# A dense stage over groups of 512 tokens, its second matrix two blocks behind the first, on one Trainium2 core

### What is the reference?

```
def _moe2_ref(x, w_in, w_out):            # x: 2304 x 512, w_in: 512 x 2048, w_out: 2048 x 512
    h = x @ w_in
    g = np.where(h >= 1, h, np.where(h <= -1, 0.0, (h + 1) ** 2 / 4.0))
    return g @ w_out
```

### Which lines change?

The dense stage takes one group of 256 tokens and then four of 512. In a wide group the second matrix of block f-2 follows the first matrix of block f, and four output tiles accumulate in four banks (4 to 7) over all 16 blocks; the activation of 8 blocks is held as a ring. The transposes of the next rows go into the banks of the first matrix. y_a for tiles from 2 on, and o_out, lie in the raw buffer `stage`, so the gathers of tiles 2 on come after the last part of w_out. The transposes of tiles 2 to 5 come within the second tile of the first group. Loops over groups are written out. The core of the diff (the fences show added and common lines, and removed ones only where they tell what was there):

```diff
-    GROUPS = N // GT
     TPG = GT // P
+    BIG, BT, BIGS = 512, 4, (N - GT) // 512
...
+            zT_h = sb("zT_h", [P, KD, BIG], F32R)
+            zT_l = sb("zT_l", [P, KD, BIG], F32R)
+            y_b = sb("y_b", [P, 2, D])
+
+        with ExitStack() as s5:
+            sb = sb_in(s5)
+            sb("below", [P, 2 * 2 * GT + 2 * FC * GT + KD * BIG])
+            y_a0 = sb("y_a0", [P, TPG, D])
+
+        z0T_h, z0T_l = (zT_h[:].rearrange("p k n -> p (k n)")[:, KD * GT * a:KD * GT * a + KD * GT].rearrange(
+            "p (k n) -> p k n", k=KD) for a in range(2))
+        g_ring_h, g_ring_l = (a[:].rearrange("p f n -> p (f n)").rearrange("p (f n) -> p f n", n=BIG)
+                              for a in (gT_h, gT_l))
+        y_a, o_out = (stage[:, a].rearrange("p (t d) -> p t d", d=D) for a in range(2))
...
-        H2_ps, Z_ps, O_ps = banks[0:4], banks[4:6], banks[6:8]
+        H2_ps, O_ps = banks[0:4], banks[4:8]
...
+        def wide_bank(f):
+            return H2_ps[(2 + f) % 4]
+
+        def wide_z_bank(v):
+            return H2_ps[(2 + v) % 4]
...
+            for t in range(NT):
+                sp.wait_ge(o_copied, t + 1)
+                for h in range(2):
+                    at = Q * (t // 2) + S * (2 * (t % 2) + h)
+                    sp.dma_start(out[at:at + Q], o_out[Q * h:Q * h + Q, o_slot(t)]).then_inc(o_stored[o_slot(t)], 16)
...
-            def next_pairs(t):
-                pool.wait_ge(zTp_done, t - TPG + 1)
-                gather_pairs(t)
-
-            for t in range(TPG, 2 * TPG):
-                next_pairs(t)
             pool.wait_ge(y_done, TILES + 1)
             first_parts("out", E + 1, 1)
             last_parts(E + 1, 1)
-            for t in range(2 * TPG, NT):
-                next_pairs(t)
+            for t in range(TPG, NT):
+                pool.wait_ge(mixed, t - 1)
+                if t >= TPG + BT:
+                    pool.wait_ge(zTp_done, t - BT + 1)
+                gather_pairs(t)
...
+                def high_f(f):
+                    if f >= 8:
+                        act.wait_ge(g_used, (FC - 1) * (g - 1) + f - 7)
+                    elif f == 0:
+                        act.wait_ge(o_done, tiles_before(g))
+                    high_g(n + f, wide_bank(f), g_ring_h[:, f % 8])
...
+                for f in range(FC):
+                    ramp_square(n + f, wide_bank(f))
                     if f:
+                        high_f(f - 1)
+                high_f(FC - 1)
+                if g < BIGS:
+                    next_z(g + 1)
+                for u in range(BT):
+                    copy_out(tiles_before(g) + u, g - 1 + (1 if u < TPG else 0))
...
+                low_pair(FP - 1)
+                for v in range(BT):
+                    mix(TPG + v)
+                next_z(1)
...
+                for f in range(FC):
+                    bound(n + f, wide_bank(f))
                     if f:
+                        low_f(f - 1)
+                    if g < BIGS and f >= 4 and f % 3 == 1:
+                        mix(tiles_before(g + 1) + (f - 4) // 3)
+                low_f(FC - 1)
+                if g < BIGS:
+                    next_z(g + 1)
...
+            def transpose_z(t, bank, entry):
                 pe.wait_ge(mixed, t + 1)
+                if entry is not None:
+                    pe.wait_ge(gl_ready, entry + 1)
                 for a in range(KD):
+                    mm = nc.tensor.transpose(bank[:, P * a:P * a + P], y_rows(t)[:, P * a:P * a + P], ident[:])
                 mm.then_inc(zTp_done, 1)
...
+            def dense_in(here, f, z_high, z_low):
+                for k in range(KD):
+                    cols = slice(FF2 * k + P * f, FF2 * k + P * f + P)
+                    high, low = Wh[:, 0, cols], Wl[:, 0, cols]
+                    nc.tensor.matmul(here, high, z_high[:, k], start=(k == 0), stop=False)
+                    nc.tensor.matmul(here, high, z_low[:, k], start=False, stop=False)
+                    mm = nc.tensor.matmul(here, low, z_high[:, k], start=False, stop=(k == KD - 1))
+                return mm
+
+            def dense_out(bank, k, g_high, g_low):
+                cols = slice(D * k, D * k + D)
+                nc.tensor.matmul(bank[:], g_high, Wh[:, 1, cols], start=(k == 0), stop=False)
+                nc.tensor.matmul(bank[:], g_high, Wl[:, 1, cols], start=False, stop=False)
+                return nc.tensor.matmul(bank[:], g_low, Wh[:, 1, cols], start=False, stop=(k == FC - 1))
...
                         if u == 0:
+                            if k % (FC // 4) == 0:
+                                pe.wait_ge(w_ready, 4 * E + 5 + k // (FC // 4))
+                            pe.wait_ge(gl_ready, k // 2 + 1)
+                        elif k >= 4 and k % 3 == 1:
+                            t = TPG + (k - 4) // 3
+                            transpose_z(t, first_z_bank(t), FP - 6 + t)
+                        mm = dense_out(O_ps[u], k, gT_h[:, k, rows], gT_l[:, k, rows])
...
+            def wide_group(g):
+                n = pairs_before(g)
+
+                def first(f):
+                    if f >= 4:
+                        pe.wait_ge(gl_ready, n + f - 3)
+                    dense_in(wide_bank(f)[:], f, zT_h, zT_l).then_inc(h2_done, 1)
+
+                def second(f):
+                    pe.wait_ge(gl_ready, n + f + 1)
+                    for u in range(BT):
+                        if f == 0:
+                            if g > 1 or u < TPG:
+                                pe.wait_ge(o_copied, tiles_before(g) - (BT if g > 1 else TPG) + u + 1)
+                            elif u == 3:
+                                pe.wait_ge(y_copied, TILES)
+                        mm = dense_out(O_ps[u], f, g_ring_h[:, f % 8, P * u:P * u + P], g_ring_l[:, f % 8, P * u:P * u + P])
+                        if f == FC - 1:
+                            mm.then_inc(o_done, 1)
+                    if f < FC - 1:
+                        mm.then_inc(g_used, 1)
+
+                def next_z(v):
+                    if g < BIGS:
+                        transpose_z(tiles_before(g + 1) + v, wide_z_bank(v), n + FC - 4 + v)
+
+                pe.wait_ge(zl_ready, tiles_before(g) + BT)
+                for f in range(FC):
+                    first(f)
+                    if f == FC - 1:
+                        next_z(0)
+                        next_z(1)
+                    if f >= 2:
+                        second(f - 2)
+                next_z(2)
+                second(FC - 2)
+                next_z(3)
+                second(FC - 1)
+
+            for t in range(TPG):
+                transpose_z(t, first_z_bank(t), None)
+            keep_busy(banks[6], 6)
             pe.wait_ge(w_ready, 4 * E + 4)
+            first_group()
+            for g in range(1, BIGS + 1):
+                wide_group(g)
 
...
```

More of the change, by code:

```diff
@@ L203, in build, with y_rows, pair_bank, first_z_bank @@
         H_ps, HT_ps, XG_ps, Y_ps = banks[2:4], banks[4:6], banks[6], banks[7]
-        H2_ps, Z_ps, O_ps = banks[0:4], banks[4:6], banks[6:8]
+        H2_ps, O_ps = banks[0:4], banks[4:8]
+        def y_rows(t):
+            return y_a0[:, t] if t < TPG else y_a[:, (t - TPG) % BT]
+        def pair_bank(p):
+            return H2_ps[(TPG + p) % 4]
+        def first_z_bank(t):
+            return H2_ps[t] if t < TPG else H2_ps[(t + 8) % 4]
+        def wide_bank(f):
+            return H2_ps[(2 + f) % 4]
+        def wide_z_bank(v):
+            return H2_ps[(2 + v) % 4]
+        def pairs_before(g):
+            return FP + FC * (g - 1)
+        def tiles_before(g):
+            return TPG + BT * (g - 1)
+        def o_slot(t):
+            return t if t < TPG else (t - TPG) % BT
         const_ready = sem("const_ready")
@@ L246, in build @@
         o_done, o_copied = sem("o_done"), sem("o_copied")
-        o_stored = [sem("o_stored0"), sem("o_stored1")]
+        g_used = sem("g_used")
+        o_stored = [sem(f"o_stored{u}") for u in range(BT)]
         block = ctx.enter_context(nc.Block())
@@ L341, in _ @@
                 keep(0, 16 * (TILES // 2) + 16)
[L344 to L351, removed]
+            for t in range(NT):
[4 more added lines that the diff above has]
+            for u in range(BT):
+                sp.wait_ge(o_stored[u], 32 * (BIGS + (1 if u < TPG else 0)))
         @block.gpsimd
@@ L504, in gather_pairs @@
             def gather_pairs(t):
-                for a, (y, back) in enumerate(((y_a, y_a_back), (y_b, y_b_back))):
+                for a, (y, back) in enumerate(((y_rows(t), y_a_back), (y_b[:, t % 2], y_b_back))):
                     pool.indirect_dma_start(
-                        out=y[:, t % TPG], out_offset=None, in_=y_sorted[:, :],
+                        out=y, out_offset=None, in_=y_sorted[:, :],
                         in_offset=bass.IndirectOffsetOnAxis(ap=pair_slot[:, a, t:t + 1], axis=0),
-                    ).then_inc(back[t % TPG], 16)
+                    ).then_inc(back[t % 2], 16)
```

(152 more changed lines are left out.)

### What does the profiler show before the change?

One profiled execution on the slowest core, in us unless ns is written; L12 is line 12 of the kernel. 1 busy time (PEld: TensorE's weight loads), 2 busy tenths in 40 slices (PEclk: granted clock), 3 DMA queues, 4 the chain that ended last, 5 costly groups with the idle time before them and its releaser, 6 DMA issues.

```text
span 1105.2 us, 19564 instructions
## 1 busy us (share of the span) xinstructions
PE 1086.5 (98%) x6672; PEld 934.1 (85%) x6673; DVE 350.5 (32%) x685; ACT 346.0 (31%) x794; POOL 355.6 (32%) x230
## 2 busy tenths in 40 slices
PE   7999989999999999999999999999999999999998
PEld 5899558888888888888888887989989899899897
DVE  5788741112211221122112212424224142241321
ACT  4567212222222222222222221524325244252341
POOL 3000059559643618081734505920010110101000
PEclk9999989999999999999999999999999999999999
DMA  9787435995442414233332402220110201102000
GB/s 233 189 242 183 143 109 206 328 338 193 169 150 67 171 47 129 99 123 123 114 114 89 158 20 79 103 58 11 47 47 9 57 14 43 50 7 57 9 10 20
DMA packets 67668, 120.41 MB, mean 109 GB/s; under 512 B 25712, under 2 KB 30704, under 8 KB 67120
## 3 DMA queue, kind: packets, MB, share of 16 engines
q0 software_dynamic: 16688, 62.66, 17.2%
q1 hardware_dynamic: 38384, 34.72, 11.3%
q10 hardware_dynamic: 12560, 22.55, 6.4%
HBM read 87.14 MB, written 32.77 MB: 108 GB/s over the span
## 4 chain that ended last, share of the span: by engine, by line
PE 89%; POOL 4%; issue 3%; DMA 2%; SPq 2%; DVE 0%; ACT 0%; ACTq 0%; POOLq 0%; DVEq 0%
PE bank L1079 7%; PE bank L1077 7%; PE bank L1078 7%; PE bank L1062 7%; PE bank L1064 7%; PE bank L1063 7%; PE bank L1140 6%; PE bank L1142 6%; PE bank L1141 6%; PE bank L1127 6%; PE bank L1126 6%; PE bank L1125 6%; PE bank L1085 3%; PE bank L943 2%; POOL Wl L390 2%
## 5 line engine op out<-in xcount | busy, mean ns | idle before, releaser
L390 POOL TENSOR_TENSOR Wl<-stage,Wh 128x2048 fp32r<-128x2048 f32 x36 | 165.8, 4607 | 3.0
L1125 PE MATMUL bank<-zT_h,Wh 128*128 128x256 f32 x576 | 163.0, 283 | 1.0 <-DVE zT_l L876 1.0
L1127 PE MATMUL bank<-zT_h,Wl 128*128 128x256 f32 x576 | 163.0, 283 | 0.0
L1126 PE MATMUL bank<-zT_l,Wh 128*128 128x256 f32 x576 | 163.0, 283 | 0.0
L842 DVE COPY y_out<-bank 128x512 f32<-128x512 f32 x43 | 29.7, 692 | 359.6 <-PE bank L1079 342.8
L1062 PE MATMUL bank<-Wh,xT_h 128*128 x344 | 138.4, 402 | 0.7 <-POOL Wl L390 0.6
L1064 PE MATMUL bank<-Wh,xT_l 128*128 x344 | 134.5, 391 | 0.0
L1077 PE MATMUL bank<-Wh,hT_h 128*128 x344 | 133.9, 389 | 0.4 <-DVE hT_l L846 0.4
L1079 PE MATMUL bank<-Wh,hT_l 128*128 x344 | 134.2, 390 | 0.0
L1063 PE MATMUL bank<-Wl,xT_h 128*128 x344 | 133.8, 389 | 0.0
L1078 PE MATMUL bank<-Wl,hT_h 128*128 x344 | 133.8, 389 | 0.0
(11 more groups left out here) (156 smaller groups left out, 1677.0 us busy)
## 6 DMA issues: line engine op xcount, KB each, us to landing
stage<-w POOLq DMA_DIRECT2D x32, 1024.0 KB
y_sorted<-y_out ACTq DMA_DIRECT2D x43, 256.0 KB
x_in<-x_sorted ACTq DMA_DIRECT2D x39, 256.0 KB
x_sorted<-gath_b SPq DMA_DIRECT2D x20, 256.0 KB
x_sorted<-gath_a SPq DMA_DIRECT2D x19, 256.0 KB
x_rows<-x_blk SPq DMA_DIRECT2D x36, 128.0 KB, 3.5
out<-o_out SPq DMA_DIRECT2D x36, 128.0 KB, 2.2
k_ring<-kT SPq DMA_DIRECT2D x8, 512.0 KB, 6.1
```

Source lines behind the costliest of these rows:

```text
L390: nc.gpsimd.tensor_tensor(Wl[:, s, cols], stage[:, c % 2], Wh[:, s, cols], ALU.subtract).then_inc(w_ready, 1)
L1125: nc.tensor.matmul(here, high, zT_h[:, k], start=(k == 0), stop=False)
L1126: nc.tensor.matmul(here, high, zT_l[:, k], start=False, stop=False)
L1127: mm = nc.tensor.matmul(here, low, zT_h[:, k], start=False, stop=(k == KD - 1))
```

### How long did it take before?

| what | before |
|---|---|
| median of 3 runs | 1105.88 us (1104.16 to 1106.07) |
| the profiled execution's own time | 1106.81 us |
| its span | 1105.2 us |
| TensorE busy | 1086.5 us, 98% |
| weight loads busy (they overlap the matmuls) | 934.1 us, 85% |
| VectorE / ScalarE / GpSimd busy | 350.5 / 346.0 / 355.6 us |
| granted TensorE clock, mean | 0.99 |
| share of the chain of waits that lies on TensorE | 89% |
| TensorE busy in 760 to 1060 us of the span | 300.0 of 300 us |
| last matmul of the dense stage starts at | 1100.69 us |

### Did it help?

The edit saved 0.51% of the run time.

The changed kernel took 1099.78 us (median of 6 runs, 1097.69 to 1102.14) where the kernel before took 1105.97 us (6 runs): ratio 0.9949, interval 0.9932 to 0.9965. That is 6.2 us less. The profiled executions have spans of 1098.3 and 1105.2 us.

The account below looks back on a forecast made before the run. The prediction took TensorE's back-to-back matmuls to bound the dense stage. It summed 1105.9 - 10.1 (fewer matmuls) + 4.6 (later first wide group) + 1.4 (stores at the end) = 1101.8 us, range 1098.5 to 1105.5.

Parts of the forecast that it names:

- The largest term of the gain: First matrix, dense stage: groups of 512 need 192 matmuls, 43.6 us, where two of 256 needed 384, 46.1 us; 10.1 us less.
- the wait ahead of the first wide group: Before the first 512-token group: gathers of tiles 2 to 5 follow the last weight part, so it starts 4.6 us later.
- Inside a wide group no waits: Groups of 512: a block's chain to its low part hides behind a whole second-matrix block, so no waits expected.
- TensorE without a wait from 690 us on: Dense stage of the kernel before: matmuls start back to back, with no wait between them, from about 690 to 1101 us.
- The tail: End of the kernel: four tiles finish 0.68 us apart, a tile's two stores take 1.14 us to issue; about 1.4 us more.
- The rival: Alternating blocks leave TensorE waiting 0.15 us for ScalarE, VectorE or instructions in each of 64 blocks; about 1111 us; slower 0.14.

### Why was the prediction right, and which of its terms missed?

The forecast was 1101.8 us (range 1098.5 to 1105.5), faster. Measured were 1099.78 us, 6.2 us less than before, so direction and range held. The largest term of the gain was right; one term of the cost was not there at all, and others were put too low or at nothing, which hid part of that.

The main cause of the outcome is the number of matmuls. TensorE is busy back to back through the dense stage (299.86 of 300 us between 760 and 1060 us in the changed kernel), and a matmul's turn, the distance to the start of the next, is 0.120 us for 256 columns and 0.227 us for 512. A straight line through these two has a fixed part of about 13 ns, and a column in 0.42 ns. The first matrix now has 768 turns fewer, forecast at 10.1 us less. With that one thing undone, the first matrix in halves of 256 columns and all else as changed, the kernel took 1110.83 us against 1099.07 for the changed kernel in the same set, and the last matmul started 10.45 us later. So the written out loops, the interleaving and the moved buffers together gave no gain of their own; with the halves the kernel was slower than the one before (ratio 1.0042). Each matmul here comes with its own weight load, so the 13 ns are those of the pair. The Trainium skill, "TensorE: Matmul & The Clock Gate", section "Back-to-back issue gap", gives an isolated gap of N / 2.4 + 2.5 ns for N columns; by it 768 turns would have given an estimate of 1.9 us, and the measured 13 ns decide.

The step that failed is the wait ahead of the first wide group (the first of 512 tokens), forecast at 4.6 us and measured at 0. Its reasoning was that rows now go into the raw buffer, so the gathers of tiles 2 to 5 (counted from 0) must follow the last weight part, at about 721.8 us as in the trace of before. That time was taken over unchanged. But the change also takes the gathers of tiles 2 and 3 from ahead of the split of the weights, so GpSimd began the split 5 us earlier (686.92 us instead of 691.97): the first gather came at 716.99 us, and tile 5 was mixed at 732.17 and transposed, without a wait, at 734.20. From first gather to tile 5 mixed the forecast had 15.8 us, and it took 15.2; that part was sound. With GpSimd held so that the split came 4.5 us later, 2.4 us of the wait appeared (49.24 us instead of 46.81 from dense start to wide group). The rest is the slack of about 2 us that the changed kernel has there. The forecast also counted the loss from 735.7 us as the start of the second group before, where the trace has 735.97.

That the range held owes something to luck. With this wait at 0 the other terms of the forecast give 1105.9 - 10.1 + 1.4 = 1097.2 us, below its range; the time came out higher because of waits and an end that it had put too low.

"Inside a wide group no waits" missed by little. The second matrix's first block needs the low part of block 0 (gT_l, the small remainder of the split activation), and VectorE makes that only after its next block. At each group's start, and once more in the last group, two turns of TensorE took 0.44 and 0.33 us instead of 0.227: about 0.32 us five times, 1.6 us. With the second matrix's start one block later, four of these five went, and a wide group took 88.93 us, not 89.28.

The forecast also had TensorE without a wait from 690 us on in the kernel before. There was one: at 720.75 us it waited for the last weight part, which ended at 721.28, and lost 0.5 us. With the split 5 us earlier that wait went, a gain that the forecast did not have.

The tail, from the start of the last matmul to the end, was forecast 1.4 us longer and was 1.8. Four tiles finish 0.68 us apart and the sync queue takes 4.94 us for their eight stores. With half of the eight given to GpSimd the sync engine was through 4.4 us after the start of the last matmul instead of 6.1, so the queue's line is the cause; the total did not fall, as the DRAIN of 3.1 us with which GpSimd closes the program then came last.

In sum, by the two traces: -10.1 for the matmuls, +1.6 for the five waits, -0.5 for the wait that went, +1.8 at the end and +0.2 ahead of the stage are -7.0 us, and -6.9 was measured. The rival, alternating blocks that leave TensorE waiting in all 64 blocks, did not come about: the waits are five.

### What carries over to other kernels?

Where TensorE runs back to back, count its turns: take the spacing of starts at two widths from the trace, and the difference is what merging narrow matmuls is worth, here 13 ns for each one saved, its weight load included. When work is moved on an in-order queue, shift all that stood behind it before reusing a time from the old trace. A term for the tail belongs in the sum whenever more results finish together than before: count the issues on their queue.

### What did the runs show of the hardware?

- A store whose DRAM side had an outer dimension of 2 ran on two of 16 DMA engines (share 0.13, 0.85 with two transfers of 64 rows) and its issue took up to 4.8 us instead of 0.6. It made the kernel 15 us slower than with the two transfers.
- GpSimd ends with a DRAIN. In the changed kernel it took 6.5 us from 955.0 us on, far from the end, and cost nothing; after four stores issued by GpSimd near the end it took 3.1 us and came last.
- After a switch from four or eight transposes to matmuls, or after a short wait, the first turn took 0.31 to 0.34 us instead of 0.227.
